# Spectral filter and two MLPs on one core: last stores of both hops moved to the load queue, rows of the second pair asked for a step sooner, two low parts moved

### Which function is being tuned?

```python
def reference(x, filt_r, filt_i, moe, moe2):          # x: (2, 3008, 256) f32
    X = np.fft.rfft(x, axis=1)
    y = np.fft.irfft(X * (filt_r + 1j * filt_i)[None], n=3008, axis=1)
    x = y.reshape(6016, 256)
    gate = sigmoid(x @ moe.w_gate)                    # (256, 1536)
    x = (gate * (x @ moe.w_val)) @ moe.w_out          # (1536, 256)
    h = x @ moe2.w_in                                 # (256, 2048)
    return (h * sigmoid(1.702 * h)) @ moe2.w_out      # (2048, 256)
```

### What does the change do?

The last store of stage A (first hop) and the last store to c_early (second hop), which ScalarE's queue issued, are issued by SP, and so is the last load of d_in for the first pair. x pieces 6 and 7 of batch 1 stand behind all c_early stores, and not between them. Two fillers run instead of four. The load of d_in for tile 2 is issued in step g == 1 of the first phase, and not in g == 2. The low part of block 4 of the first pair is made by GpSimd with a semaphore of its own. The low part of weight unit 3 stands at the end of VectorE's work in step 1, behind two ring parts.

```diff
+C_SET = (0, 0, 1, 1, 2, 3)
-FILLERS = 4
+FILLERS = 2
+POOL_BLOCK = 4
+FIRST_LOWS = (0, 2, 5, 1, 3, 6)
+def x_done(p):
+    return 7 * p - (p > 0)
...
 # SP
-            for p in range(A_CHUNKS // 2 - 1):
+            for p in range(A_CHUNKS // 2):
                 store_a(p)
                 if p == 3:
                     load_x(1, 0)
...
-            for p in range(5):
+            for p in range(len(C_PIECES)):
                 store_c_early(p)
-                load_x(1, p + 3)
+                if p < 3:
+                    load_x(1, p + 3)
                 if p == 3:
                     sp.wait_ge(d_zeroed, 1)
                     load_first_d(0, 2)
-            load_first_d(1, 2)
+                if p == 4:
+                    load_first_d(1, 2)
+            for p in (6, 7):
+                load_x(1, p)
             load_first_d(2, 1)
+            load_first_d(3, 1)
...
-                if phase == (1, 0) and g == 2:
+                if phase == (1, 0) and g == 1:
                     sp.wait_ge(c_stored, 32)
                     load_d(2)
...
 # GpSimd
             for n in range(UP_RING):
                 sums_of_w(n)
+            pool.wait_ge(x_high, FIRST_ORDER.index(POOL_BLOCK) + 1)
+            w = pair_width(0)
+            nc.gpsimd.tensor_tensor(area0[:, 1, POOL_BLOCK, 0:w], xs0[:, POOL_BLOCK, 0:w],
+                                    area0[:, 0, POOL_BLOCK, 0:w].bitcast(F32), ALU.subtract).then_inc(x4_ready, 1)
...
 # ScalarE
             for a in range(A_CHUNKS):
                 evac_a(a)
-            p = A_CHUNKS // 2 - 1
-            act.wait_ge(a_evac, A_CHUNKS)
-            act.dma_start(a_rows(0, 4 * p, NH), a_fg[0:2 * SLOTS, 4 * p:NH, :]).then_inc(a_stored, 16)
             act.wait_ge(a_stored, 16 * (A_CHUNKS // 2))
...
-            k0, k1 = C_PIECES[-1]
-            act.wait_ge(c_evac, BC_CHUNKS)
-            act.dma_start(early_rows(0, k0, k1), spectrum(k0, k1)[0:4 * EARLY, :, :]).then_inc(c0_last_stored, 16)
             evac_late(6)
             high_of_w(0)
             evac_late(8)
             high_of_w(1)
             evac_late(10)
-            act.wait_ge(c0_last_stored, 16)
-            dst, src = first_d(len(D_FIRST) - 1)
-            act.dma_start(dst, src).then_inc(d_loaded, 16)
...
 # VectorE
             low_of_first(1)
-            low_of_first(4)
...
                     gated(n, BLOCK_B)
-                    if n == 1:
-                        low_of_w(3)
                     if phase == (1, 0):
                         low_blocks(n, True)
                     if not turn:
                         low_of_gated(n, BLOCK_D)
                     low_of_gated(n, BLOCK_C)
+                    if n == 1:
+                        low_of_w(3)
```

More of the change, by code:

```diff
@@ L591, in spectral_mlp @@
         c_done, c_evac = sem("c_done"), sem("c_evac")
-        c0_stored, c_stored, cb_stored = [sem(f"c0_stored{p}") for p in range(3)], sem("c_stored"), sem("cb_stored")
-        c0_last_stored = sem("c0_last_stored")
+        c0_stored, c_stored, cb_stored = [sem(f"c0_stored{p}") for p in range(4)], sem("c_stored"), sem("cb_stored")
         d_loaded, d_done = sem("d_loaded"), sem("d_done")
@@ L605, in spectral_mlp @@
         x_raw, x_sums, x_high, x_ready = sem("x_raw"), sem("x_sums"), sem("x_high"), sem("x_ready")
+        x4_ready = sem("x4_ready")
         y_sums, y_high, y_ready = sem("y_sums"), sem("y_high"), sem("y_ready")
@@ L698, in store_c_early @@
                 sp.wait_ge(c_evac, k1 // 2)
-                sp.dma_start(early_rows(0, k0, k1), spectrum(k0, k1)[0:4 * EARLY, :, :]).then_inc(c0_stored[p // 2], 16)
+                sp.dma_start(early_rows(0, k0, k1), spectrum(k0, k1)[0:4 * EARLY, :, :]).then_inc(c0_stored[C_SET[p]], 16)
             def load_first_d(piece, stores):
@@ L856, in _ @@
                 if phase == (1, 0) and g == 11:
-                    sp.wait_ge(x_ready, 14)
+                    sp.wait_ge(x_ready, x_done(2))
                     for j in (BC_CHUNKS, BC_CHUNKS + 1):
@@ L860, in _ @@
                 if phase == (2, 0) and g == 7:
-                    sp.wait_ge(x_ready, 21)
+                    sp.wait_ge(x_ready, x_done(3))
                     for j in (BC_CHUNKS + 6, BC_CHUNKS + 7):
@@ L1010, in keep_x @@
                 if t > 2 and t % 2 == 0 and k == 0:
-                    act.wait_ge(x_ready, 7 * (t // 2))
+                    act.wait_ge(x_ready, x_done(t // 2))
                     act.wait_ge(cb_stored, 32 * min(6 * (t // 2 - 1), BC_CHUNKS))
@@ L1587, in product @@
                 if g == 0:
-                    if layer == 1:
-                        pe.wait_ge(x_ready, 7 * p + (ORDER if p else FIRST_ORDER).index(xb) + 1)
+                    if layer == 1 and p:
+                        pe.wait_ge(x_ready, x_done(p) + ORDER.index(xb) + 1)
+                    elif layer == 1 and xb == POOL_BLOCK:
+                        pe.wait_ge(x4_ready, 1)
+                    elif layer == 1:
+                        pe.wait_ge(x_ready, FIRST_LOWS.index(xb) + 1)
                     else:
```

### Where does the old version spend its time?

One profiled execution on the slowest core, in us unless ns is written; L12 is line 12 of the kernel. 1 busy time (PEld: TensorE's weight loads), 2 busy tenths in 40 slices (PEclk: granted clock), 3 DMA queues, 4 the chain that ended last, 5 costly groups with the idle time before them and its releaser, 6 DMA issues.

```text
span 1161.0 us, 15296 instructions
## 1 busy us (share of the span) xinstructions
PE 1135.8 (98%) x5030; PEld 920.7 (79%) x5030; DVE 752.5 (65%) x1198; ACT 678.1 (58%) x1202; POOL 74.5 (6%) x111
## 2 busy tenths in 40 slices
PE   7988999999999999999999999999999999999998
PEld 2346788788888888888888888888888888888887
DVE  0656567778778777667565667565667665677665
ACT  3645556566766666566555556555556555556654
POOL 0533400001200000000000000000000000000000
PEclk9899999999999999999999999999999999999999
DMA  8997776665555656534545344544344544434430
GB/s 272 367 324 241 254 253 210 211 216 169 179 222 205 232 207 209 179 121 150 200 160 175 117 168 150 197 157 171 121 168 148 174 168 168 153 135 135 182 118 35
DMA packets 67491, 215.42 MB, mean 186 GB/s; under 512 B 6452, under 2 KB 30804, under 8 KB 66932
## 3 DMA queue, kind: packets, MB, share of 16 engines
q1 hardware_dynamic: 64160, 204.36, 50.9%
q0 software_dynamic: 1824, 8.32, 2.0%
q10 hardware_dynamic: 1428, 1.76, 0.5%
HBM read 169.98 MB, written 44.43 MB: 185 GB/s over the span
## 4 chain that ended last, share of the span: by engine, by line
PE 91%; DMA 3%; SPq 2%; DVE 2%; ACT 1%; issue 1%; DVEq 0%; ACTq 0%
PE pre L1551 16%; PE pre L1552 16%; PE pre L1553 16%; PE acc L1551 13%; PE acc L1553 13%; PE acc L1552 13%; PE pre L1515 2%; DMA x_fg<-x_dram 2%; PE pre L1475 1%; SPq L680 1%; SPq L716 1%; DMA a_scratch<-a_fg 1%; PE acc L1522 0%; DVE ring L1366 0%; DVE sig L1360 0%
## 5 line engine op out<-in xcount | busy, mean ns | idle before, releaser
L1551 PE MATMUL pre<-area,ups 128*128 128x512 f32 (+1 forms) x840 | 328.3, 391 | 4.2 <-DVE prod_bg L1212 1.5
L1552 PE MATMUL pre<-area,ups 128*128 128x512 f32 (+1 forms) x840 | 325.3, 387 | 0.0
L1553 PE MATMUL pre<-area,ups 128*128 128x512 f32 (+1 forms) x840 | 325.0, 387 | 0.0
L1123 ACT CAST ring<-sig 128x512 fp32r<-128x512 f32 (+1 forms) x336 | 204.9, 612 | 191.9 <-DVE sig L1360 191.9
L1551 PE MATMUL acc<-ring,downs 128*128 128x512 f32 (+1 forms) x672 | 260.3, 387 | 2.5 <-DVE ring L1366 2.2
L1553 PE MATMUL acc<-ring,downs 128*128 128x512 f32 (+1 forms) x672 | 259.8, 387 | 0.0
L1552 PE MATMUL acc<-ring,downs 128*128 128x512 f32 (+1 forms) x672 | 259.5, 386 | 0.0
L1366 DVE TENSOR_TENSOR ring<-sig,ring 128x512 fp32r<-128x512 f32 (+1 forms) x336 | 226.5, 681 | 7.4 <-ACT ring L1123 0.2
L1336 DVE TENSOR_TENSOR pre<-pre,p_sb 128x512 f32<-128x512 f32 (+1 forms) x120 | 82.6, 688 | 218.5 <-PE pre L1553 214.0
L1360 DVE TENSOR_TENSOR sig<-sig,pre 128x512 f32<-128x512 f32 (+1 forms) x252 | 167.7, 671 | 37.6 <-ACT sig L1115 33.1
L1551 PEld LDWEIGHTS pre<-area,ups 128*128 128x128 f32 x840 | 158.1, 188 | 40.6 <-DVE pre L1336 2.7
(11 more groups left out here) (103 smaller groups left out, 650.5 us busy)
## 6 DMA issues: line engine op xcount, KB each, us to landing
ups<-up_scratch SPq DMA_DIRECT2D x100, 896.0 KB, 4.6
downs<-down_scratch SPq DMA_DIRECT2D x70, 512.0 KB, 5.2
up_scratch<-ups SPq DMA_DIRECT2D x20, 896.0 KB, 4.8
down_scratch<-downs SPq DMA_DIRECT2D x14, 512.0 KB, 4.2
filt_bg<-filt_dram SPq DMA_DIRECT2D x12, 512.0 KB, 6.4
x_fg<-x_dram SPq DMA_DIRECT2D x15, 384.0 KB, 8.4
raws<-w_dram SPq DMA_DIRECT2D x16, 256.0 KB, 5.2
out_dram<-o_sb POOLq DMA_DIRECT2D x8, 512.0 KB, 4.8
```

The source lines that it names most:

```text
L1123: nc.scalar.copy(ring(q, pos)[0][:, 0:w], sig[:, pos, 0:w]).then_inc(gh_ready, 1)
L1551: nc.tensor.matmul(dst, wh, h, start=start, stop=False, skip_group_check=onto)
L1552: nc.tensor.matmul(dst, wh, l, start=False, stop=False, skip_group_check=onto)
L1553: return nc.tensor.matmul(dst, wl, h, start=False, stop=stop, skip_group_check=onto)
```

### How fast was the old version?

| | before |
|---|---|
| time, median of 3 runs | 1162.16 us (1162.16 to 1162.44) |
| the profiled execution's own time | 1162.89 us |
| its span | 1161.0 us |
| PE busy | 1135.8 us (98%) |
| DVE busy | 752.5 us (65%) |
| ACT busy | 678.1 us (58%) |
| POOL busy | 74.5 us (6%) |
| DMA, mean | 186 GB/s, 215.42 MB |

### What happened to the run time?

Run time stayed within half a per cent, down by 0.28%.

| | before | after |
|---|---|---|
| time, median | 1162.16 us (8 runs, 1158.55 to 1163.40) | 1158.20 us (8 runs, 1155.61 to 1159.19) |
| ratio | | 0.9972, 95% interval 0.9959 to 0.9986 |
| profiled execution's own time | 1162.89 us | 1158.39 us |
| its span | 1161.0 us | 1156.6 us |
| PE busy | 1135.8 us | 1132.6 us |

By the ratio the change is faster by 0.28%, between 0.14 and 0.41%; the two medians by themselves differ by 4.0 us, 0.34%. The two profiled executions differ by 4.4 us of span. In the first fortieth of the span before (0 to 29.03 us) TensorE was busy for 20.90 us, which is 72% and not 79%.

The account below looks back on a forecast made before the run. From about 80 us on TensorE bounds the kernel, so gains come from the first 120 us; 1.3 + 0.6 + 0.4 + 1.0 + 2.3 = 5.6 us, less 1 us, gave 1157.5 us, range 1154.5 to 1161.5.

Parts of the forecast that it names:

- first hop: Last a_scratch store, 6.79 us on ScalarE's queue with matrix B behind it: in the load queue, 1.3 us less.
- second hop: Last x piece, then fillers, before the main loop: fillers save 1.8 us, x lands 1.2 us later, 0.6 us gain left.
- The load of the second pair's rows: Main loop: rows asked for a step earlier, ahead of a unit's and a down block's stores, remove a 2.3 us wait.
- The weight unit's low part: Main loop chain at 95.85 us: a 1.05 us step goes behind the ring parts TensorE waited for, gaining 1.0 us.
- the way to the slower side: Late c_early store and x pieces hold stage D up by 5 us more than counted, giving about 1162.8 us.
- The fillers: End of the second hop: two fillers instead of four, which took 3.67 us, cost about 1.8 us less.
- The block on GpSimd: Start of main loop: block 4's low part leaves VectorE, GpSimd takes longer; 0.4 us counted of a 0.69 us step.
- The one microsecond taken off: Deduction of 1 us from the 5.6 us sum, as gains at the start often meet the next wait.

### Why the forecast time was right, though its terms were not

The forecast was 1157.5 us, 1154.5 to 1161.5 us, and 1158.2 us was measured. The main cause of the gain is that two waits of TensorE in the main loop, 2.29 us for d_in and 2.05 us for the ring (of which 0.81 us is left), went, and with each the stretch at half clock that followed it. The two moves that did this, alone on the old kernel, took it from 1161.7 to 1155.7 us, 6.0 us; in the traces the stretch from stage D of the first pair to stage D of tile 3 fell by 7.0 us (58.34 to 51.35 us), twice the 3.5 us of the waits. The rest of the change gave some of it back: by the ratios to the old kernel, 0.9947 and 0.9972, 0.25% or 2.9 us.

**The load of the second pair's rows (d_in for tile 2), forecast 2.3 us; it was 4.** Asked for a step sooner in the load queue, d_in was there when stage D of tile 2 came. The mechanism was right, the term too small: behind the wait of 2.3 us the granted clock had gone from 1.00 to 0.50 of 2.4 GHz, that is 1.2 GHz, and the mean over 122 to 126 us was 0.57. The next 12 us of work took 1.7 us longer for it. With this load alone put back the kernel took 1162.2 us, 4.0 us more; its trace had 1.53 us of wait and again 1.7 us by the clock, 3.3 us.

**The weight unit's low part, forecast 1.0 us; it was 3.** It was a step of 1.05 us on VectorE ahead of the ring parts that TensorE waited for, and the wait for the ring fell by 1.24 us. But behind the wait of 2.05 us the clock had been halved too, until 101.5 us, and behind the 0.81 us that are left it stays full: 1.8 us more (start times from this down product to tile 2, less the wait for d_in). With this move alone undone the kernel took 1161.25 us, 3.05 us more; its trace lost 1.25 us by the wait and 1.6 us by the clock.

A page of the Trainium skill, "TensorE: Matmul & The Clock Gate", section "HAM oscillation — how this bites in real kernels", says that a wait for a transfer can leave the next stretch throttled, and that this costs half of the throttled time on top of the wait. The trace agrees on the cost: stretches of some 3.5 us at 0.50, and 1.8 and 1.7 us lost by the start times behind them. The waits of that page's example are of about 3 to 5 us; here waits of 1.53 to 2.29 us did it, one of them for VectorE and not for a transfer.

**The second hop, forecast 0.6 us of gain; it lost about 4.2 us.** This is the step that failed. The hop's last store and two pieces of x (6 and 7) were moved behind one another in the load queue, and two fillers instead of four run. The forecast took the landing of the last x piece, said that it would come 1.2 us later, and subtracted this from the fillers' 1.8 us. The landing was about right: TensorE resumed at 67.81 us, at 68.10 us before, which is 1.2 us later once the 1.5 us by which stage C ended sooner is counted. Left out was how much work waits behind it. Before, piece 6 had come early and only 4 matmuls of stage A were left, 1.96 us. Now both pieces came last, 8 were left, and behind the idle time of 4.36 us the granted clock was 0.50, so they took 6.66 us. Of these 4.7 us more, some 1.7 us are the four matmuls (0.43 us each at full clock) and 3.0 us the clock. The two x pieces alone put back between the stores gave 1153.4 us, 4.8 us less than the whole change (ratios to the old kernel 0.9924 and 0.9972). From the last copy of stage C to stage D pass 14.58 us in the kernel before, 18.80 us after and 13.87 us with the x pieces put back: without the x order the hop gains 0.7 us, with a wait of 0.93 us for d_in in it. It is nearly the way to the slower side that the forecast named: stage D held up by 5 us more than counted, priced at 1162.8 us, where its own terms give 1162.5 us. Stage D came 4.8 us later than counted, and the clock terms of the main loop hid it. The range held the time because two misses of opposite sign cancelled.

**The fillers, forecast 1.8 us within that term.** At full clock they do cost that (3.67 us for four, 1.96 us for two). But with two instead of four alone, beside the loop moves, the kernel took 1155.1 us against 1155.7 us, ratios 0.9953 and 0.9947 to the old kernel, which can't be told apart. In its traced execution, the slowest of eight, the clock fell behind a wait of 1.56 us for x and ahead of the fillers, and two took 3.75 us. What their mean effect is stays open.

**The first hop, forecast 1.3 us; 1.4 us in the mean of the traces.** Its last store was moved from ScalarE's queue to the load queue, and landed 2.8 us sooner in the mean (five traced kernels with the new order, three with the old), but stage B began only 0.3 us sooner, with starts from 29.28 to 31.82 us. A filter and an x piece, issued ahead of the store before (19.68 and 20.32 us, the store at 21.05 us), are issued behind it now (21.07 and 21.71 us, the store at 20.72 us), the DMA engines' share at 24 to 30 us is 0.97 to 1.01 and not 0.50 to 0.64, and the load of b_main stands among them. That this sharing slows it is the likely reading and was not tested alone. What stays is that the second load no longer comes late (0.27 to 0.78 us of wait in the old order): the first six matmuls of stage B take 5.4 and not 6.3 us in the mean, and stage C ended 1.4 us sooner in the mean. In the times it isn't confirmed: with this store alone moved, beside the loop moves, the kernel took 1155.8 us, against 1155.7 us without, ratios 0.9963 (0.9948 to 0.9978) and 0.9947 (0.9932 to 0.9962) to the old kernel. Its one trace, of its fastest execution (1152.9 us), has stage B 1.3 us sooner. What the store alone gives stays open. A page of the Trainium skill, "DMA: Bandwidth & Descriptors", section "Issuing engines are not separate DMA queues", says that transfers of all issuers interleave on the same 16 engines. Taken by that, a store in another queue still goes over the same engines, and what it wins is its place among the transfers; the traces fit it: of the 2.8 us that the store won, the load behind it gave back 2.5 us up to the start of stage B.

**The block on GpSimd, forecast 0.4 us; about 0.5 us.** From the first product of the loop to the first down product the kernel after wins 1.78 us, 1.24 us of it by the ring. The rest is what this move leaves, with a new wait of 0.7 us for GpSimd in it. The two traces with the loop moves and without this block move need 22.22 us from stage D of the first pair to the first down product, the kernel after and the one with the x pieces put back 21.70 and 21.80 us. No run isolated it.

The one microsecond taken off for gains that meet a next wait answers to nothing in the traces: the sum, term by term, was 1.5 - 4.2 + 0.5 + 3.0 + 4.0 = 4.8 us against 5.6 us forecast, and the spans differ by 4.4 us.

### What carries over to other kernels?

Price a wait of TensorE by its length and by the granted clock in the microseconds behind it: read the table by stage there, because busy time at half clock looks like work. When transfers are put in another order, count for each the work that can only start when it lands, and not just when the last one lands; here one late piece would have left 4 matmuls behind it, two left 8 and a halved clock. A change of many parts that meets its forecast may hide a part that loses, and taking the parts one by one, onto the old kernel or out of the new one, finds it: here the two x pieces left at their old places gave a kernel of 1153.4 us, a gain of 0.76% (0.60 to 0.93%) in place of 0.28%.

### What did the runs show of the hardware that was not expected?

- Behind short waits TensorE's clock fell to half. Behind waits of 2.05, 2.06, 2.29 and even 1.53 us in the main loop the granted clock went to 0.50; behind waits of 0.81 us it stayed at 1.00 in six kernels. Behind these it fell only after the work had resumed: the wait for the ring ended at 97.91 us, and the first matmul of 0.63 us began at 98.47 us.
- The same is seen in the first 100 us of the eight traces. Behind 1.56 us (two fillers) and 1.77 us (the a_scratch store moved) of waiting for x the clock fell to 0.50, behind 1.28 us (kernel before) and all shorter idle stretches it stayed at 1.00; the 1.46 us at the very start of each kernel did nothing to it. What lies between 1.28 and 1.53 us was not measured, nor whether the same wait always does the same. It doesn't explain the whole spread of the runs: with the a_scratch store moved beside the loop moves, the fastest run (1152.87 us) had a mean clock of 0.994 and the slowest (1157.64 us) 0.996.
- A sooner store brought its load little sooner where the DMA engines were full: a_scratch landed 2.8 us sooner in the mean and stage B began 0.3 us sooner in the mean (starts from 29.3 to 31.8 us, where the old order had 30.6 to 31.2 us), with their share near 1.00 in place of 0.50 to 0.64 meanwhile.
